# Attention and two layers on one core: the order of row tops and masks in the first batch

**Profiler page.** How to read it: one execution, slowest core, us unless ns; L and a number is a source line. 1 busy time by engine, 2 the same in 40 slices (tenths; PEclk the granted TensorE clock), 3 DMA queues, 4 the chain that set the end, 5 groups by cost and what they waited for, 6 DMA issues and landing times.

```text
span 1144.4 us, 21010 instructions
## 1 busy us (share of the span) xinstructions
PE 1105.3 (97%) x7472; PEld 1040.3 (91%) x7472; DVE 763.8 (67%) x1977; ACT 644.6 (56%) x1230; POOL 583.5 (51%) x657
## 2 busy tenths in 40 slices
PE   5899899999999999999999999899999999999998
PEld 4677899999999999999999999889999999999997
DVE  5777677677677677776721014588787777778775
ACT  4777665656556565666533336555555555555554
POOL 5888887676766676667544445322222222222222
PEclk9999999999999999999999999999999999999999
DMA  5444322122212222121010204500101001010000
GB/s 138 130 142 122 104 62 70 53 65 68 59 53 58 60 59 69 49 65 54 22 48 15 88 2 151 166 7 1 56 1 56 1 1 56 1 56 1 29 1 28
DMA packets 72969, 64.81 MB, mean 57 GB/s; under 512 B 26016, under 2 KB 58272, under 8 KB 72864
## 3 DMA queue, kind: packets, MB, share of 16 engines
q1 hardware_dynamic: 67952, 58.45, 17.8%
q10 hardware_dynamic: 4912, 5.01, 1.3%
HBM read 49.28 MB, written 13.63 MB: 55 GB/s over the span
## 4 chain that ended last, share of the span: by engine, by line
PE 88%; DVE 4%; ACT 3%; issue 2%; POOL 1%; DMA 1%; SPq 0%; POOLq 0%; ACTq 0%; DVEq 0%
PE acc L130 8%; PE acc L131 8%; PE acc L132 8%; PE hidden L130 7%; PE hidden L132 7%; PE hidden L131 7%; PE pT L947 6%; PE scores L130 3%; PE scores L132 3%; PE scores L131 3%; PE pT L132 3%; PE pT L130 3%; PE pT L131 3%; PE outs L976 3%; PE outs L977 3%; PE scores L936 3%
## 5 line engine op out<-in xcount | busy, mean ns | idle before, releaser
L540 POOL TENSOR_TENSOR g_lo<-g,g_hi 128x384 fp32r<-128x384 f32 x96 | 97.7, 1017 | 314.1 <-ACT g_hi L571 314.1
L514 POOL TENSOR_SCALAR probs<-probs,inv_sum,flat 128x576 f32<-128x576 f32 x144 | 120.5, 838 | 125.9 <-DVE inv_sum L793 125.5
L130 PE MATMUL hidden<-x_hi,w_hi 128*128 128x256 f32 x576 | 170.7, 296 | 2.4 <-DVE x_lo L818 1.6
L130 PE MATMUL acc<-g_hi,w_hi 128*128 128x256 f32 x576 | 164.0, 285 | 0.2 <-POOL g_lo L535 0.2
L131 PE MATMUL acc<-g_lo,w_hi 128*128 128x256 f32 x576 | 163.0, 283 | 0.0
L132 PE MATMUL acc<-g_hi,w_lo 128*128 128x256 f32 x576 | 162.8, 283 | 0.0
L132 PE MATMUL hidden<-x_hi,w_lo 128*128 128x256 f32 x576 | 162.7, 282 | 0.0
L131 PE MATMUL hidden<-x_lo,w_hi 128*128 128x256 f32 x576 | 162.5, 282 | 0.0
L757 DVE TENSOR_SCALAR_CACHE_REDUCE s_neg<-scores 128x576 f32<-128x576 f32 x126 | 95.0, 754 | 69.8 <-PE scores L937 69.7
L530 POOL TENSOR_TENSOR rg<-rg 128x256 f32<-128x256 f32 x144 | 99.7, 692 | 76.0 <-ACT rg L645 75.1
L571 ACT ACTIVATE pt_hi<-pT 128x640 fp32r<-128x640 f32 x108 | 76.2, 706 | 69.0 <-PE pT L947 65.4
(11 more groups left out here) (116 smaller groups left out, 3085.5 us busy)
## 6 DMA issues: line engine op xcount, KB each, us to landing
k_raw<-kT SPq DMA_DIRECT2D x64, 144.0 KB, 2.9
q_raw<-qT SPq DMA_DIRECT2D x62, 144.0 KB, 3.0
y<-w_in SPq DMA_DIRECT2D x26, 256.0 KB, 2.7
y<-w_out SPq DMA_DIRECT2D x26, 256.0 KB, 3.0
x<-y ACTq DMA_DIRECT2D x9, 512.0 KB, 2.9
x_raw<-x SPq DMA_DIRECT2D x6, 768.0 KB, 4.9
out<-y SPq DMA_DIRECT2D x18, 256.0 KB, 2.4
v_raw<-v SPq DMA_DIRECT2D x32, 128.0 KB, 2.7
```

Of the source, the lines that this page charges most:

```text
L130: pe.matmul(out, a_hi, b_hi, start=first, stop=False, **flags)
L514: pool.tensor_scalar(probs[:, t, :], probs[:, t, :], inv_sum[:, t:t + 1], flat[:, t:t + 1], ALU.mult, ALU.add).then_inc(probs_ready, 1)
L540: pool.tensor_tensor(g2_lo[:, k % GRING, :], g2[:, k % 2, :], g2_hi[:, k % GRING, :].bitcast(F32), ALU.subtract).then_inc(g2_split, 1)
```

**Old kernel.**

| what | value |
|---|---|
| median of 3 runs | 1146.25 us (1144.66 to 1147.87) |
| span of the profiled execution | 1144.4 us |
| busy over the span | TensorE 97%, VectorE 67%, ScalarE 56%, GpSimd 51% |
| 70 to 100 us (first batch), busy of 30 us | TensorE 27.78, VectorE 22.47, ScalarE 23.41, GpSimd 24.34 |
| 140 to 150 us (first layer beside tiles), busy of 10 us | TensorE 10.00, VectorE 6.64, ScalarE 6.74, GpSimd 9.84 |

**Reference program.**

```python
scores = scale * np.matmul(q, k.transpose(0, 1, 3, 2))      # 4 batches, 8 heads, 576 x 576, head 64
thresh = np.max(scores, axis=-1, keepdims=True) - tau       # tau = 0.02
scores = np.where(scores >= thresh, scores, -1000000000.0)
attn = np.exp(scores - np.max(scores, axis=-1, keepdims=True))
attn = attn / (np.sum(attn, axis=-1, keepdims=True) + 1e-09)
x = (attn @ v) as 2304 tokens x 512
x = np.maximum(x @ w_in, 0.0) ** 2 @ w_out                  # 512 -> 2048 -> 512
h = x @ w2_in
out = (h * np.tanh(softplus(h))) @ w2_out                   # 512 -> 2048 -> 512
```

**Change tried.** VectorE takes a slot's row tops ahead of the mask of the tile before, in the first batch as it already did in the later ones. The first tile's scores are computed from the unsplit queries and keys as soon as both are loaded, and the next head's keys and queries are loaded over them only after that. The split of the first layer's weights moves three slots later.

```diff
-        WEIGHTS_AT = {3 * f + 1 + (1 if f >= Y_ONLY else 0): f for f in range(FT)}
+        WEIGHTS_AT = {3 * f + 4 + (1 if f >= Y_ONLY else 0): f for f in range(FT)}
...
                     sp.wait_ge(k_ready, h)
                     sp.wait_ge(q_ready, h)
+                if h == 1:
+                    sp.wait_ge(scores_ready, 1)
...
             for s in range(SLOTS):
+                if s < TILES:
+                    row_tops(s)
                 if 0 <= s - 1 < WHOLE_TILES:
                     mask(s - 1)
-                if s < TILES:
-                    row_tops(s)
...
             def score_tile(n):
                 p, j = n // PER, n % PER
-                if j == 0:
+                if j == 0 or n == 1:
                     pe.wait_ge(k_ready, 2 * p + 1)
                     pe.wait_ge(q_ready, 2 * p + 1)
...
+            def first_scores():
+
+                pe.wait_ge(k_loaded, 32)
+                pe.wait_ge(q_loaded, 32)
+                for half in range(2):
+                    mm = pe.matmul(scores_of(0)[:, half, 0:HALF], q_raw[0:HD, 0:P],
+                                   k_raw[0:HD, half * HALF:(half + 1) * HALF], start=True, stop=True)
+                mm.then_inc(scores_ready, 1)
...
-            score_tile(0)
+            first_scores()
```

**Forecast.** In the first batch a loop, no full engine, sets the slot; then TensorE is full. Order 2, first scores 1.5, GpSimd perhaps 1, less up to 1, sum to about 3.5 to 4 us: 1142.5 us, range 1138 to 1147.

**Effect.** The edit hardly moved the run time (+0.25%).

The change made the kernel slower: 1148.16 us median (1146.26 to 1149.51, 20 runs) against 1145.31 us (1143.66 to 1147.87, 20 runs) before, a ratio of 1.0025 with a 95% interval of 1.0019 to 1.0031, about 2.9 us.

What follows compares the result with a forecast made beforehand.

Steps and rivals of the forecast that it cites:

- The prediction's last step: From the layers on TensorE is full and passes the early sum, about 3.5 to 4 us, to the end.
- up to 1 us back: Beside the first layer, GpSimd nearly full: one more weight split there loses up to 1 us of the gain.
- the 3.5 us forecast for the order and the first scores: First batch: some 2 us net from tops ahead of masks, and 1.5 us at the start from earlier raw scores.
- the 1 us for the freed GpSimd: First tiles: weights split three slots later leave GpSimd free, perhaps 1 us of the longest wait.
- the 1.5 forecast: Kernel start: raw scores begin before both splits, saving 1.5 us of VectorE's 1.59 us wait for first scores.
- 0.05 us a slot, some 2 us: First batch, 36 slots: the new order tolerates a late exponential, gaining about 0.05 us each, some 2 us net.
- Its two loops: First batch: old loop tops, exponential, mask, about 2.48 us at best; new loop mask, scores, tops, about 2.56 us.
- The loop of tops, scores and mask: First batch, new order: mask 0.82, scores 0.79, about 0.2 handing over, tops 0.75; about 2.56 us sets the slot.
- The way to the other side: First batch: scores wait for TensorE's weighings in most slots, each grows 0.2 us, kernel 1150 us; slower given 0.17.
- the term that had been called small: One more weight split beside the first layer, where GpSimd is nearly full: up to 1 us back.

**Why the prediction was wrong.**

**The main cause.** The three-slot shift of the weight splits costs more than all the rest of the change brings. With the shift taken out and the other parts kept, the kernel took 1145.48 us where the whole change took 1148.47 on the same chip, and the kernel before 1146.14. The shift alone, added to the kernel before, made it 1147.64 us (ratio 1.0013, 1.0004 to 1.0021). The prediction's last step, that TensorE passes on to the end whatever is won or lost early, held: from tile 53, behind the last weight split, to the end all traces take 967.7 to 968.5 us.

**Where it is lost.** The shift takes the weight splits out of slots 1 and 38 and puts one into slot 37 and one into slot 50, where ScalarE also has a key, query or value split. At slot 37 the high part of the weights, 1.05 us, stands ahead of the copy of a transposed tile that TensorE waits for, and TensorE's pause grows from 1.1 to 2.06 us. At slot 50 it stands ahead of the first layer's rectifier, and TensorE waits another 0.58 us at the next product; the row tops behind it come 1.1 us later. The Trainium skill's page "PSUM — Partial Sum Buffer", section "Engine vs sequencer instructions", says that ScalarE's queue is strict first in, first out; the trace agrees: the transposes that the copy reads ended at 113.33 us, and it starts at 115.20, right behind the split at 114.26.

**The clock made the first stall dearer.** In two traces with this pause of 2.05 to 2.06 us, one of the whole change and one of the shift alone, the granted clock fell behind it to 0.50, the 1.2 GHz level, and the weighing that follows took 3.41 and 3.88 us; in another trace of the whole change, with the same pause, the clock held 1.00 and it took 2.43. Against the kernel with the same order and no shift, the stretch from the row tops of tile 34 to those of tile 41, around slot 37, was longer by 0.8 us where the clock held (23.75 against 22.95) and by 2.3 us where it fell (25.22). With 1.1 us from slot 50 the shift costs 1.9 or 3.3 us in these traces; the measured difference is 3.0 by medians and 2.4 by means. Why the clock fell in one execution and not in another is not known.

**The step that failed.** The prediction priced the shift at "up to 1 us back", because one more split then stands beside the first layer, where GpSimd is nearly full. It cost 2.4 to 3.0 us, and on another engine. With only the splits of slots 37 and 50 moved, to 35 and 52, GpSimd still has four splits beside the layer, both stalls are gone, and the ratio to the kernel before is 1.0005 (0.9996 to 1.0014) in place of 1.0025. What counts is what stands behind the split in ScalarE's list in that slot. ScalarE, busy 6.74 of 10 us beside the first layer, was not looked at. The gains failed as well: of the 3.5 us forecast for the order and the first scores, the kernel without the shift shows 0.66 us, at most 1.6 by its interval, and the 1 us for the freed GpSimd is not seen.

**The gain at the start did not last.** The first row tops come 1.33 us earlier in the first pair of traces (8.13 against 9.46 us), close to the 1.5 forecast, but that is partly luck: over all traces they stand at 8.13 to 8.42 us with the new first scores and at 8.85 to 9.46 without. And TensorE's early score matmuls take 0.44 us each, 0.29 later on, and with tops ahead of masks those scores stand on the loop: the slots of tiles 2 to 4 take 2.93, 3.69 and 3.94 us, against 2.46, 2.35 and 2.52 before, and at tile 4 the kernel is 0.70 us behind. Freeing GpSimd of the first split, put at 1 us, shows no gain in the new order: at tile 10 a trace with the shift stands at 36.07 us and one without at 35.97. This is one pair of traces; the other trace of the whole change stands at 34.73, with its score matmuls faster 3.7 us sooner.

**The new order's gain did not reach the end.** The prediction allowed 0.05 us a slot, some 2 us. Its two loops, 2.48 us before and 2.56 after, were not measured alike: 2.48 runs from one start of the tops to the next, 2.56 is a sum of lengths, and so summed the rows of the old loop give 2.56 as well. Nine slots in the middle of the batch (tiles 19 to 28) take 24.04 us before and 23.99 after, 2.67 us a slot in both. From tile 10 to tile 34 the kernel before takes 64.78 us and the kernel with the order alone 64.01, nearly all of the difference in one slot (3.49 against 2.79 us); but at tile 41 the two are 0.15 us apart. VectorE's 26.8 us of waiting, mostly for the exponential, became 27.2 us, mostly for the scores. In the middle of the batch both chains of waits run through TensorE's weighings and transposes and ScalarE's copies of the transposed tiles, and these the order does not touch. The loop of tops, scores and mask that the prediction summed is not what ends last there. With the order alone the kernel took 1146.09 us against 1146.14 (ratio 0.9994, 0.9986 to 1.0003).

**The way to the other side** that was named, slots grown by 0.2 us because scores wait for weighings, did not happen in the middle of the batch; the slower time came from the term that had been called small.

**What stays open.** With the split of slot 37 alone moved, to slot 35, the trace has neither the pause of 2.06 us nor the fall of the clock, yet the kernel took 1147.04 us against 1144.73, ratio 1.0018 (1.0009 to 1.0027), not clearly less than the whole change. Moving the split of slot 50 as well brought it to 1146.02, and a rest of up to 1.6 us is not ruled out. That both moves together take most of the cost away is measured; the share of each in the median is shown by traces only. Of 31 runs of the whole change, 9 took 1146.26 to 1147.16 us and 22 took 1147.64 to 1149.98. The trace without the fall of the clock is from a run of the first kind and the one with it from the second, but the second was also 1.34 us later at tile 10, so two traces do not show what parts the runs.

**What to carry to other kernels.**

Before moving a piece of work to another slot, list for every engine that has a part in it what else it does in that slot, and what waits for the piece behind it: an engine busy two thirds of the time still stalls TensorE when 1 us is put in front of the one copy that TensorE needs. When a wait is taken away in a loop and the slot does not get shorter, look for the wait that took its place before counting it as gain: here VectorE's wait for ScalarE's exponential went from 22.9 to 1.2 us, and its waits for TensorE's scores from 3.9 to 26.0.

**What the runs showed of the hardware.**

A pause of TensorE of about 2.06 us was followed by a fall of its granted clock to 0.50 in two traces and not in a third. In the five traces where this pause was 1.1 us, the clock stayed at 1.00 from 112 to 124 us. The clock also fell to 0.50 between 740 and 750 us in all eight traces, for longer in four of them (mean clock of the ten microseconds 0.66) than in the other four (0.83). Next to no cost of that shows: from tile 53 to the end the first four take 968.1 us on average, the others 967.9. The Trainium skill's page "TensorE: Matmul & The Clock Gate", section "Part 1: The HAM clock gate (the "warmup" mystery)", has two states of the clock in its table, 1.2 and 2.4 GHz; the 0.50 from 118 to 120 us and the 1.00 around it agree, and the 0.81 from 116 to 118 us is the mean of a stretch in which it changed, from 1.00 in its first microsecond to 0.50 in its last half.

The times of one kernel spread over some 3 us, and part of that can be seen at the start of its traces. TensorE's score matmuls went from 0.44 to 0.29 us at 21.6 us in one trace of the whole change and at 25.4 us in the other, and by tile 10 the two stood 1.34 us apart. The granted clock reads 1.00 there in both, so the profile does not show what changed.
